# Split weights made over three tiles in place of two, paired score chunks on a 64x64 array layout, and a new hand-written order for the first tile

## The diff under test

**Weights.** `KEEP` becomes 3: units 0, 3, 6, ... are stored in tile 0, units 1, 4, ... in tile 1, units 2, 5, ... in tile 2. Raw units: 68 in tile 0 as before, of which 23 are stored in place of 34; 45 in tile 1 in place of 34; 22 in tile 2 in place of none. That makes 135 raw units, 68 stores and 205 reloads.

**Scores of tiles 0 and 1.** The host lays the two halves of the keys of a head above each other, so a load of k has 288 columns (144 KB) in place of 576 (288 KB). Every chunk is computed as four products on quarters of the array (64*64), where most were two on halves. In tile 1 chunks 2i and 2i+1 are asked for together: the first waits for what the second needs as well. The planner gets a cost `SHAPE` for a change between the row-tiled steps and the others, and prefers to stay with the kind that it has.

**Function table.** A one-element `warm` activation with Mish is put where tile m-1 ends (tile 0: after the last `x_high`), and `exp` is kept out from there to the 16th `mish`.

**The last output block** is copied and stored in two halves of 256 columns, the right one issued from ACT's queue.

**First tile.** The letters of `FIRST_TILE` are new; the counts of each letter are the same.

```diff
-KEEP = 2
+KEEP = 3
...
+SHAPE = 0.1
...
     "PE": ({"s": "scores", "t": "tpose", "v": "values"},
-           "sssssstttsstttsstvtvtstsvvtvststtttsvsvvtttstsvttvtstsvvvtvtttvttttvvvvv"),
+           "sssssstttsstttssvvtttssvtttvsstttvstsvtttvvssvvtttstsvvvtttvttvttttvvvvv"),
...
+                two = whole and not alone and C % 2 == 0
+                ends = [(("mask", C - 1), near)] if two else []
+                for H in heads_in(C) + (heads_in(C + 1) if two else []):
                     ends += [(("q_scaled", H), near), (("q_low", H), near), (("k_low", H), near)]
-                time = (0.6 if alone else 0.7) if whole else 0.53 * len(heads_in(C))
+                time = 0.56 if whole else 0.53 * len(heads_in(C))
...
+        add("ACT", 0.22, 0, ("warm", m), (("x_high", 0, DC - 1) if m == 0 else unit_end(UNITS * m - 1), 0.0), table="mish")
...
-                    if kind == "exp" and mished % FC1:
+                    if kind == "exp" and in_mish:
...
-            t, _, _, e, k = min((s for s in open_steps if s[3] == soon[3] and s[0] <= soon[0] + PATIENCE[soon[3]]), key=lambda s: s[1:3])
+            t, _, _, e, k = min((s for s in open_steps if s[3] == soon[3] and s[0] <= soon[0] + PATIENCE[soon[3]]),
+                                key=lambda s: (s[3] == "PE" and tiled(s[4]) < in_tiles, s[1], s[2]))
...
-                        for H in heads_in(C):
-                            q, k = qk_of(H)
-                            left = n * (H % 2)
-                            q0, q1 = max(b * P, left), min((b + 1) * P, left + n)
-                            last = nc.tensor.matmul(s_banks(C)[q0 - b * P:q1 - b * P, half, :], q[rows, q0 - left:q1 - left],
-                                                    k[rows, half * HALF:(half + 1) * HALF], start=True, stop=True)
+                        for to in (slice(0, DH), slice(DH, P)):
+                            odd, at = divmod(b * P + to.start, n)
+                            q, k = qk_of(2 * J + odd)
+                            last = nc.tensor.matmul(s_banks(C)[to, half, :], q[rows, at:at + DH],
+                                                    k[rows], start=True, stop=True)
...
+            def warm():
+                act.activation(warmed, q_scale, ACT.Mish)
...
+            def keep_right():
+                m, d = len(TILES) - 1, DC - 1
+                right = slice(left_of(m, d), TILES[m])
+                act.wait_ge(right_ready, 1)
+                cols = slice(sum(TILES[:m]) + right.start, sum(TILES))
+                act.dma_start(out_t[d, :, cols], o_sb[:, d % 2, right]).then_inc(right_stored, 16)
...
-                dve.tensor_copy(o_sb[:, d % 2, 0:TILES[m]], m_bank(m, N_O + d)).then_inc(out_ready, 1)
+                width = left_of(m, d)
+                dve.tensor_copy(o_sb[:, d % 2, 0:width], m_bank(m, N_O + d)[:, 0:width]).then_inc(out_ready, 1)
+                if width < TILES[m]:
+                    dve.tensor_copy(o_sb[:, d % 2, width:TILES[m]], m_bank(m, N_O + d)[:, width:]).then_inc(right_ready, 1)
```

64 lines of the change are left out of this document (42 added, 22 removed).

## What the kernel has to compute

```python
batch, n_heads, seq, head_dim = (4, 8, 576, 64)
scores = scale * np.matmul(q, k.transpose(0, 1, 3, 2))
thresh = np.max(scores, axis=-1, keepdims=True) - tau
scores = np.where(scores >= thresh, scores, -1000000000.0)
attn = np.exp(scores - np.max(scores, axis=-1, keepdims=True))
attn = attn / (np.sum(attn, axis=-1, keepdims=True) + 1e-09)
x = heads side by side of np.matmul(attn, v)       # [2304, 512]
h = x @ w_in                                       # [512, 2048]
y = (h * np.tanh(softplus(h))) @ w_out             # [2048, 512]
g, val = y @ w_gate, y @ w_val                     # [512, 1536] each
out = (g * sigmoid(g) * val) @ w_out2              # [1536, 512]
```

## Baseline

| | |
|---|---|
| median of 3 runs | 1128.69 us (1128.66 to 1129.42) |
| the profiled execution's own time | 1129.18 us |
| its span in the profile | 1127.3 us |
| PE busy | 1108.6 us, 98% of the span |
| DVE, ACT, POOL busy | 472.4, 459.3, 501.6 us |

### One profiled run, no edit

How to read it: one execution, slowest core, us unless ns; L and a number is a source line. 1 busy time by engine, 2 the same in 40 slices (tenths; PEclk the granted TensorE clock), 3 DMA queues, 4 the chain that set the end, 5 groups by cost and what they waited for, 6 DMA issues and landing times.

```text
span 1127.3 us, 16940 instructions
## 1 busy us (share of the span) xinstructions
PE 1108.6 (98%) x6008; PEld 912.8 (81%) x6008; DVE 472.4 (42%) x939; ACT 459.3 (41%) x814; POOL 501.6 (44%) x688
## 2 busy tenths in 40 slices
PE   6999999999999999999999999999999999999998
PEld 3598888889888899887787778887787878888887
DVE  6636766521765762007554650036455510001210
ACT  6776555445544551344433440454343312401210
POOL 5677566645644663345334560454343322400220
PEclk9999999999999999999999999999999999999999
DMA  5487677888666788654454587554443456555552
GB/s 181 159 295 267 212 249 253 272 286 272 217 215 205 249 281 275 204 197 168 139 178 153 163 276 228 196 195 155 143 168 130 165 161 217 188 196 196 189 199 98
DMA packets 94626, 230.76 MB, mean 205 GB/s; under 512 B 16208, under 2 KB 31568, under 8 KB 94544
## 3 DMA queue, kind: packets, MB, share of 16 engines
q1 hardware_dynamic: 94400, 229.68, 61.6%
q10 hardware_dynamic: 144, 0.00, 0.0%
HBM read 189.27 MB, written 40.37 MB: 204 GB/s over the span
## 4 chain that ended last, share of the span: by engine, by line
PE 94%; DMA 3%; SPq 1%; DVE 1%; issue 1%; POOL 1%; ACT 1%; ACTq 0%; DVEq 0%
PE ps_m L729 24%; PE ps_m L731 24%; PE ps_m L730 24%; PE ps_x L802 6%; PE ps_x L828 5%; PE ps_s L757 3%; PE ps_s L771 2%; PE ps_s L772 2%; DMA w_raw<-weights 1%; PE ps_m L828 1%; DMA q_raw<-qt 1%; PE ps_x L824 1%; POOL p_t L1132 0%; PE ps_m L802 0%; DMA k_f<-kt 0%
## 5 line engine op out<-in xcount | busy, mean ns | idle before, releaser
L729 PE MATMUL ps_m<-x_hi,w_sp 128*128 128x512 f32 (+2 forms) x800 | 300.9, 376 | 2.8 <-ACT g_raw L949 1.7
L731 PE MATMUL ps_m<-x_hi,w_sp 128*128 128x512 f32 (+2 forms) x800 | 295.4, 369 | 0.0
L730 PE MATMUL ps_m<-x_lo,w_sp 128*128 128x512 f32 (+2 forms) x800 | 295.1, 369 | 0.0
L729 PE MATMUL ps_m<-g_hi,w_sp 128*128 128x512 f32 (+2 forms) x560 | 211.9, 378 | 0.1
L731 PE MATMUL ps_m<-g_hi,w_sp 128*128 128x512 f32 (+2 forms) x560 | 206.9, 369 | 0.0
L730 PE MATMUL ps_m<-g_lo,w_sp 128*128 128x512 f32 (+2 forms) x560 | 206.7, 369 | 0.0
L729 PEld LDWEIGHTS ps_m<-x_hi,w_sp 128*128 128x128 f32 x800 | 150.2, 188 | 32.0 <-issue 10.5
L1026 DVE SCALAR_TENSOR_TENSOR p_t<-ps_s,thr,p_t 128x576 f32<-128x576 f32 x144 | 116.4, 815 | 138.8 <-ACT p_t L926 127.4
L731 PEld LDWEIGHTS ps_m<-x_hi,w_sp 128*128 128x128 f32 x800 | 150.2, 188 | 22.2
L730 PEld LDWEIGHTS ps_m<-x_lo,w_sp 128*128 128x128 f32 x800 | 150.3, 188 | 19.5
L1019 DVE TENSOR_REDUCE nmax<-ps_s 128x1 f32<-128x576 f32 x144 | 107.3, 752 | 86.2 <-PE ps_s L772 72.3
(11 more groups left out here) (62 smaller groups left out, 1196.1 us busy)
## 6 DMA issues: line engine op xcount, KB each, us to landing
w_sp<-scratch SPq DMA_DIRECT2D x238, 512.0 KB, 3.3
scratch<-w_sp SPq DMA_DIRECT2D x68, 512.0 KB, 3.9
w_raw<-weights SPq DMA_DIRECT2D x102, 256.0 KB, 4.2
k_raw<-kt SPq DMA_DIRECT2D x56, 288.0 KB, 3.8
v_f<-v SPq DMA_DIRECT2D x64, 128.0 KB, 2.4
out_t<-o_sb SPq DMA_DIRECT2D x12, 256.0 KB, 4.0
k_f<-kt SPq DMA_DIRECT2D x8, 288.0 KB, 4.0
q_raw<-qt SPq DMA_DIRECT2D x8, 256.0 KB, 4.5
```

The costliest lines, as they stand in the source:

```text
L729: nc.tensor.matmul(ps, w_h, x_h, start=first, stop=False)
L730: nc.tensor.matmul(ps, w_h, x_l, start=False, stop=False)
L731: return nc.tensor.matmul(ps, w_l, x_h, start=False, stop=last)
```

## Timing with the edit

The kernel now needs 1.0% less time.

| | before | after |
|---|---|---|
| median, beside each other | 1128.7 us (1128.66 to 1129.42, 4 runs) | 1117.2 us (1116.83 to 1117.4, 4 runs) |
| the profiled execution's own time | 1129.18 us | 1116.83 us |
| span | 1127.3 us | 1115.0 us |

The ratio is 0.9896, 95% interval 0.9879 to 0.9913: 1.0% faster.

The account below looks back on a forecast made before the run. PE was taken to set the pace nearly everywhere. Terms -4.5 - 1.0 - 0.2 - 1.7 - 0.25 + 0.6 = -7.05 took the profiled 1129.18 to 1122.1, or 1121.7 us on the median's scale; range 1118.4 to 1126.9.

Parts of the forecast that it names:

- What bounds the kernel: Whole program: PE sets the pace nearly everywhere, so only fewer PE waits or less time for the same matmuls help.
- Score blocks and changes of layout: Beside tile 0's feed-forward part: paired chunks save 2.5 us, 20 fewer layout changes 2.0; sum -4.5, bounds -2.1 and -5.6.
- First tile: First tile from 22.2 us on: fewer blocks and layout changes make -1.9 us, booked as -1.0, bounds 0 and -1.9.
- I book half: First tile: only 1.0 of 1.9 us counted, since some of PE's gain would turn into waits on other engines.
- The start: Up to the first score: halved k load, then scaled q late at 5.22; -0.2 us, bounds 0 and -0.36.
- Mish table: Tile 1's start: loading the table earlier removes PE's wait for the first mish; -1.7 us, bounds 0 and -1.7.
- Weights over three tiles: 33 more raw units in tiles 1 and 2: 0.03 us of waits each, partly offset by lighter traffic; booked +0.6 us.
- The bound on the good side: Best case for keeping weights over three tiles: -1.5 us, with the wait at 212 us going too.
- Less traffic: Tile 0 moves 5.8 MB less, 12%; raw loads should land earlier and waits of 4.64 and 3.61 us shrink.
- The end: Last output block copied and stored in halves: net -0.25 us, bounds +0.14 and -0.35.
- Rival D: Slower, chance 0.06: late raw weights in tiles 1 and 2 cost PE about 1.6 us each; with 8, 1133.8 us.

Follow-up runs that it names:

- e4: Changed kernel with every chunk of tile 1 asked for alone, the preference for row-tiled steps kept: 1119.25 us, ratio 0.9910.
- e10: Changed kernel with the first tile's third and fourth exp on ACT put ahead of the second and third w_high: 1114.75 us, ratio 0.9877.
- e2: Kernel before with weights kept over three tiles (KEEP = 3) as the only edit: 1131.06 us, ratio 1.0015.
- e5: Changed kernel without the planner's cost and preference for the array's layout (SHAPE = 0), pairs still asked for together: 1118.35 us, ratio 0.9906.
- e11: Changed kernel with the planner told that a raw weight takes 4.5 us to land in place of 3.0: 1116.28 us, ratio 0.9888.
- e9: Kernel before with only the changed planner's durations for scores and values: 1128.68 us, ratio 0.9993.
- e6: Changed kernel without the early Mish table load, exp again allowed until the first mish: 1122.28 us, ratio 0.9938.
- e12: Kernel before with the early Mish table load and its exp rule alone: 1126.22 us, ratio 0.9972.
- e1: Changed kernel with split weights stored in tiles 0 and 1 only (KEEP = 2): 1117.4 us, ratio 0.9893.
- e7: Changed kernel with k of tiles 0 and 1 loaded twice over again, 288 KB a head in place of 144 KB: 1117.18 us, ratio 0.9897.
- e8: Kernel before with every chunk of tiles 0 and 1 as four products on quarters of the array: 1127.34 us, ratio 0.9982.

## Looking back

### Why the prediction was wrong in size and right in kind

- **What bounds the kernel: right.** PE set the pace, and each gain came as fewer waits of PE or as the same matmuls in less time.
- **Score blocks and changes of layout: right.** The blocks of two take 1.13. Score time beside tile 0 went from 18.25 to 15.84 us, 2.4 less (2.5 predicted); changes went from 59 to 39, and the rest of the stretch without its waits fell by 6.83 - 1.68 - 2.41 = 2.7, where 20 x 0.10 made 2.0. Of the 2.7, 1.35 lie in the feed-forward matmuls and 1.33 among the transposes (14.63 to 13.30 us), and neither is resolved further. e4 takes the pairs away and loses 4.0 without its new wait; the quarters' 0.8 makes it 4.8 of the 5.15 seen.
- **First tile: the step "I book half" was too low, by less than it looks.** I argued that DVE, ACT and POOL at 70 to 77% would turn PE's gain into waits. The rest of the first tile gained 2.18, more than the full 1.9: scores took 2.07 us less and transposes 1.15, while PE's waits grew by 1.13, 1.03 of it for the mask (2.62 for 1.59) that e10 then shortened. But the clock rose at 19.4 in the one profiled execution and at 17.0 in the other, and that is luck. Executions with like moments stand 1.4 us apart: from the first score on 50.15 (before, rise at 19.4) and 50.18 (e2, 19.6) against 48.74 (e5 and e11, 19.3 and 19.7), and 49.36 (e9, 17.6) against 47.97 (after, 17.0). So the edits gave 1.4 where I booked 1.0, and 0.8 came by the clock. The medians lie 0.85 us less apart than the two profiled executions; that this is the same 0.8 is not shown.
- **The start: mis-sized,** -0.64 for -0.2. I let the scaled q be late at 5.22 next; it moved as well.
- **Mish table: right in the sum, too small in what it protects.** The wait of 1.69 is gone. But the edit is worth 5 us in the changed kernel (e6), since without it three tiles bring a wait of 3.57 us and the half clock, and some 3 in the one before (e12).
- **Weights over three tiles: the step that failed most.** I counted two waits in 102 raw units, took 0.03 us a unit, and booked +0.6. In place of it: 1.68 us of waits beside tile 0 gone, 0.46 net more beside tile 1 (the new 1.18, less an old 0.29 and 0.43 not placed), 1.12 less beside tile 2: with the 0.07 of the last stretches 2.4 less, 3.0 off the term. And most of it does not come from the weights. e1 puts them back to two tiles, and its waits are as long beside tile 1 (1.29 for 1.18) and 1.03 longer beside tile 2; its median is no worse. A rate of waits per unit was the wrong model: each is one place where a step that PE needs stands behind a late one in an in-order queue, any edit of the plan reshuffles these places, and a plan with many such edits may lose all the old ones. The bound on the good side (-1.5) held one wait only, where three (1.50, 0.69 and 0.29) could go.
- **Less traffic: no gain by it.** 40 GB/s less beside tile 0 shortened nothing that e1 or e7, which put traffic back, would have given away.
- **The end: right,** -0.22 for -0.25.
- **Rival D fell.** One event of its kind stood in the 33 new raw units. Its second leg was the Trainium skill's rule in "SBUF — State Buffer", section "SBUF: two separate sides", on a lock that makes GpSimd and VectorE wait for each other; the prediction let each of the new low parts on DVE be longer by it. They were not: 48 of 885 ns in the mean before, 64 of 842 after (the median is 693 in both); POOL's 54 of 1299 became 71 of 1321. Single ones of up to 1.95 us before and 1.62 after fit such a lock, and no run tried it by itself. The groups of the changed kernel, by line:

```profile
L1187 POOL TENSOR_TENSOR w_sp<-w_raw,w_sp 128x512 fp32r<-128x512 f32 x71 | 93.7, 1321 | 59.2 <-ACT w_sp L1005 57.2
L1094 DVE TENSOR_TENSOR w_sp<-w_raw,w_sp 128x512 fp32r<-128x512 f32 x64 | 53.9, 842 | 107.3 <-ACT w_sp L1005 106.7
```

The sum by its own steps: 7.05 predicted; 0.4 more at the start, 0.4 in the rest of the first tile and 0.8 by the earlier clock there, 0.6 in the blocks and changes and 3.0 in the waits make 12.3, which is the 12.35 measured between the profiled executions.

**Open.** Which reshuffling took away each of the waits near 212, 382 and 667 us was not found edit by edit. For the one at 212 two disjoint sets of edits each suffice. What picks the rhythm of the 448-column matmuls was not found.

### What to carry to other kernels

A term made of local prices (a block, a change of layout, a copy) came out close: 4.5 predicted, 4.8 by e4 and e8, 5.15 between the two traces without the waits. Before a stretch's difference is laid to an edit, take off what one execution may have by luck, here the moment at which the clock rises (0.8 us) and the rhythm (up to 1.2 us). What an edit of a planned order does to waits cannot be had from a rate: read for each wait which step PE needed and which late step stood ahead of it in the queue, and give "all of them go" a place in the range, as "new ones come" had. And when an edit alone is worthless or harmful, try it with its neighbour: three tiles cost 0.15% alone and nothing with the early table load, which keeps away a long wait of PE and the half clock that came with it.
